# Two of four slots with both halves of a projection as rounded products, and the adding transfers issued a slot later

### Which function is being tuned?

```python
def _attn_ref(q, k, v, agents):                 # q, k, v: 12480 x 128; agents: 49 x 128
    scale = 1.0 / np.sqrt(q.shape[-1])
    def sm(a, b):
        s = scale * (a @ b.transpose(0, 2, 1))
        s = s - s.max(-1, keepdims=True)
        e = np.exp(s)
        return e / (e.sum(-1, keepdims=True) + 1e-09)
    agent_v = sm(agents, k) @ v
    return sm(q, agents) @ agent_v

def _moe_ref(x, w_in, w_out, a, b):             # w_in: 128 x 2048, w_out: 2048 x 128
    h = x @ w_in
    P = a[0] + a[1] * h + a[2] * h**2 + a[3] * h**3
    Q = 1.0 + np.abs(b[0]) * np.abs(h) + np.abs(b[1]) * h**2
    return (P / (Q + 1e-06)) @ w_out

def _moe2_ref(x, w_in, w_out, s, b):
    r = np.maximum(x @ w_in, 0.0)
    return (s * (r * r) + b) @ w_out

# result: _moe2_ref(_moe_ref(_attn_ref(...)))
```

### What does the change do?

`BOTH` grows from `(0,)` to `(0, 2)`: two of four slots now do both chunks as rounded products, so the 45 slots 30, 34, ... 206 do six rounded matmuls in place of one fp32 and three rounded ones. Both of these rings are rounded by VectorE, with 960 columns; the two others are rounded by ScalarE, with 480, as before. The accumulating transfers are issued with `LAG_ACC = 3` at the head of a slot's work on GpSimd, not with `LAG_NEG = 2` behind its square: a transfer that stood behind the square of slot j stands ahead of the square of slot j + 1. To make room, buffers of the attention part are laid into the space of `wout2_sb`, whose load waits for the last use of them.

```diff
@@ -69,6 +69,7 @@
 
 LAG_OUT1 = 4
 LAG_NEG = 2
+LAG_ACC = 3
 LAG_HID2 = 13
 LAG_SQ = LAG_HID2 + 1
 LAG_OUT2 = 15
@@ -84,9 +85,10 @@
 Q_BUFS = 4
 R_BUFS = 4
 G_BUFS = 4
-BOTH = (0,)
+BOTH = (0, 2)
 SINGLES = [b for b in range(G_BUFS) if b not in BOTH]
 PAIR_FROM = 28
+BOTH_STEP = G_BUFS // len(BOTH)
 EVEN_SPLIT_SLOT = 7
 W2_SPLIT_SLOT = 1
 WORK = (U_BUFS + Y_BUFS + Q_BUFS + R_BUFS) * 2 * TILE
@@ -131,16 +133,22 @@
         score_space = sb("score_space", [PB, max(KBLKS, (TILES - 1) * TB), N_AG])
         scores = score_space[:, 0:KBLKS, :]
         q_scored = score_space[0:BLK, 0:(TILES - 1) * TB, :]
-        part_max = sb("part_max", [STACK, KCHUNKS])
         ag_max = sb("ag_max", [STACK, 1])
-        max_diag = sb("max_diag", [STACK, STACK])
-        max_row = sb("max_row", [PB, N_AG])
-        exp_part = sb("exp_part", [PB, EC, N_AG])
-        exp_sum = sb("exp_sum", [PB, N_AG])
         den = sb("den", [STACK, 1])
-        av_sb = sb("av_sb", [STACK, D])
-        fold = sb("fold", [128, N_AG])
-        av_cols = sb("av_cols", [D, 2, LO_ROW])
+        wout2_sb = sb("wout2_sb", [128, CHUNKS, D])
+        scratch = wout2_sb[:].rearrange("p c d -> p (c d)")
+        exp_part = scratch[0:PB, 0:EC * N_AG].rearrange("p (j a) -> p j a", a=N_AG)
+        at_scratch = EC * N_AG
+        max_row = scratch[0:PB, at_scratch:at_scratch + N_AG]
+        exp_sum = scratch[0:PB, at_scratch + N_AG:at_scratch + 2 * N_AG]
+        fold = scratch[:, at_scratch + 2 * N_AG:at_scratch + 3 * N_AG]
+        at_scratch += 3 * N_AG
+        max_diag = scratch[0:STACK, at_scratch:at_scratch + STACK]
+        part_max = scratch[0:STACK, at_scratch + STACK:at_scratch + STACK + KCHUNKS]
+        at_scratch += STACK + KCHUNKS
+        av_sb = scratch[0:STACK, at_scratch:at_scratch + D]
+        av_cols = scratch[0:D, at_scratch + D:at_scratch + D + 2 * LO_ROW].rearrange("p (h a) -> p h a", h=2)
+        q_first = scratch[0:D, at_scratch + D + 2 * LO_ROW:at_scratch + D + 2 * LO_ROW + TILE]
         avT = av_cols[:].rearrange("p h a -> p (h a)")[:, 0:STACK]
         w_in1_sb = sb("w_in1_sb", [D, FF])
         w_in2_sb = sb("w_in2_sb", [D, FF])
@@ -159,13 +167,11 @@
         pair_lo = sb("pair_lo", [128, len(BOTH), 2, TILE], F32R)
         g_neg = sb("g_neg", [128, len(SINGLES), 1, TILE], F32R)
         g_lo = sb("g_lo", [128, len(SINGLES), 1, TILE], F32R)
-        wout2_sb = sb("wout2_sb", [128, CHUNKS, D])
         coef_row = sb("coef_row", [1, 8])
         coef = sb("coef", [128, 8])
         coef_abs = sb("coef_abs", [128, 8])
         coef_den = sb("coef_den", [128, 3])
         bias2 = sb("bias2", [128, 1])
-        q_first = sb("q_first", [D, TILE])
         q_ring = rbuf.rearrange("p r c n -> p r (c n)")
         q_max = sb("q_max", [BLK, TB])
         q_sum = sb("q_sum", [BLK, TB])
@@ -269,7 +275,7 @@
 
         wout1_odd = wout1_sb[:].rearrange("p (o two) d -> p o two d", two=2)[:, :, 1, :]
 
-        wout1_even = wout1_sb[:].rearrange("p (o s two) d -> p o s two d", s=G_BUFS, two=2)[:, :, BOTH[0]:BOTH[-1] + 1, 0, :]
+        wout1_even = wout1_sb[:].rearrange("p (o s two) d -> p o s two d", s=G_BUFS, two=2)[:, :, BOTH[0]:BOTH[-1] + 1:BOTH_STEP, 0, :]
 
         def split_of(first, j, lag):
 
@@ -359,6 +365,7 @@
             load_q(2)
             load_q(3)
             sp.dma_start(w_in2_sb[:], w_in2).then_inc(win2_landed, 16)
+            sp.wait_ge(aw_ready, 4)
             sp.dma_start(wout2_sb[:], w_out2.rearrange("p (c d) -> p c d", c=CHUNKS)).then_inc(wout2_landed, 16)
             for k in range(2):
                 sp.sem_inc(y_stored[k], 16)
@@ -950,6 +957,15 @@
             def slot(at, at2, tile, first, j):
                 p = j % PAIRS
                 next_tile = first // PAIRS + 1 < TILES
+                if is_split(first, LAG_ACC):
+                    gb = (j - LAG_ACC) % G_BUFS
+                    neg, low, c0 = split_of(first, j, LAG_ACC)
+                    pool.wait_ge(*neg_made(tile, j, LAG_ACC))
+                    pool.sem_inc(lo_begun, 1)
+                    pool.wait_ge(g_copied[gb], ring_count(tile, j, LAG_ACC))
+                    pool.sem_inc(lo_next, 1)
+                    nc.gpsimd.dma_start(low.bitcast(F32), neg.bitcast(F32),
+                                        accum_op=ALU.add).then_inc(glo_ready[gb], 16)
                 if runs(first, LAG_SQ):
                     r = rbuf[:, (j - LAG_SQ) % R_BUFS]
                     pool.wait_ge(relu_ready, at(1 - LAG_SQ))
@@ -973,15 +989,6 @@
                     pool.wait_ge(even_hi_ready, 1)
                     pool.wait_ge(u_ready, at(1))
                     nc.gpsimd.tensor_tensor(even_neg_lo[:], even_hi[:].bitcast(F32), wout1_even, ALU.subtract).then_inc(even_neg_lo_ready, 1)
-                if is_split(first, LAG_NEG):
-                    gb = (j - LAG_NEG) % G_BUFS
-                    neg, low, c0 = split_of(first, j, LAG_NEG)
-                    pool.wait_ge(*neg_made(tile, j, LAG_NEG))
-                    pool.sem_inc(lo_begun, 1)
-                    pool.wait_ge(g_copied[gb], ring_count(tile, j, LAG_NEG))
-                    pool.sem_inc(lo_next, 1)
-                    nc.gpsimd.dma_start(low.bitcast(F32), neg.bitcast(F32),
-                                        accum_op=ALU.add).then_inc(glo_ready[gb], 16)
                 if p == Q_SUM_SLOT and next_tile:
                     q_divide(tile(0, 2))
                 if p == Q_SUM_SLOT + 1 and next_tile:
```

### What did one profiled run look like?

One profiled execution on the slowest core, in us unless ns is written; L12 is line 12 of the kernel. 1 busy time (PEld: TensorE's weight loads), 2 busy tenths in 40 slices (PEclk: granted clock), 3 DMA queues, 4 the chain that ended last, 5 costly groups with the idle time before them and its releaser, 6 DMA issues.

```text
span 1191.8 us, 16208 instructions
## 1 busy us (share of the span) xinstructions
PE 1175.8 (99%) x4658; PEld 812.0 (68%) x4658; DVE 1072.0 (90%) x1126; ACT 1079.1 (91%) x1323; POOL 635.2 (53%) x490
## 2 busy tenths in 40 slices
PE   8999999999999999999999999999999999999998
PEld 3776666667667676666766767667676767667665
DVE  3799989999999999999999999999999999999940
ACT  4599989999999999999999999999999999999963
POOL 0121456556646656555665565565566565556565
PEclk9989999999999999999999999999999999999999
DMA  9830024545445444445445445454454554454440
GB/s 372 312 96 9 1 67 100 125 116 133 116 120 128 124 116 123 115 124 129 122 113 132 121 118 131 109 130 116 124 132 107 133 124 115 124 127 123 115 100 17
DMA packets 63043, 144.70 MB, mean 121 GB/s; under 512 B 7144, under 2 KB 47656, under 8 KB 61096
## 3 DMA queue, kind: packets, MB, share of 16 engines
q0 software_dynamic: 27072, 57.27, 27.3%
q1 hardware_dynamic: 35944, 87.09, 19.0%
HBM read 23.42 MB, written 6.39 MB: 25 GB/s over the span
## 4 chain that ended last, share of the span: by engine, by line
PE 77%; DVE 10%; issue 6%; ACT 4%; DMA 3%; DVEq 0%; ACTq 0%; SPq 0%; POOLq 0%
PE acc L616 23%; PE acc L546 8%; PE hid L588 6%; PE hid L590 6%; PE hid L589 6%; PE hid L522 6%; PE hid L523 6%; DVE work L917 3%; DVE work L885 3%; PE acc L559 3%; PE acc L555 3%; PE acc L554 3%; DVE work L899 3%; ACT work L699 1%; PE acc L441 1%
## 5 line engine op out<-in xcount | busy, mean ns | idle before, releaser
L961 POOL TENSOR_TENSOR work<-work 128x960 f32<-128x960 f32 x208 | 370.9, 1783 | 248.5 <-DVE work L917 108.2
L616 PE MATMUL acc<-work,wout_sb 128*128 128x480 f32 x832 | 368.3, 565 | 0.0
L885 DVE TENSOR_TENSOR work<-work,hid 128x960 f32<-128x960 f32 x208 | 238.7, 1148 | 32.6 <-ACT work L699 32.4
L899 DVE SCALAR_TENSOR_TENSOR work<-work,coef_den 128x960 f32<-128x960 f32 x208 | 260.2, 1251 | 0.0
L890 DVE SCALAR_TENSOR_TENSOR work<-work,coef,hid 128x960 f32<-128x960 f32 x208 | 252.5, 1214 | 6.5
L917 DVE SCALAR_TENSOR_TENSOR work<-work,coef 128x960 f32<-128x960 f32 x208 | 251.9, 1211 | 5.9 <-ACT work L732 4.2
L729 ACT ACTIVATE work<-hid 128x960 f32<-128x960 f32 x208 | 204.0, 981 | 33.0 <-PE hid L590 32.2
L616 PEld LDWEIGHTS acc<-work,wout_sb 128*128 128x128 f32 x832 | 157.1, 189 | 102.4 <-issue 89.0
L522 PE MATMUL hid<-q_att,aw_hi 113*128 113x480 f32 x416 | 224.0, 539 | 1.8 <-DVE work L890 1.7
L699 ACT ACTIVATE work<-hid,coef 128x960 f32<-128x960 f32 x208 | 225.3, 1083 | 0.0
L724 ACT ACTIVATE work<-work 128x960 f32<-128x960 f32 x208 | 211.2, 1015 | 2.2 <-DVE work L899 2.2
(11 more groups left out here) (126 smaller groups left out, 1291.0 us busy)
## 6 DMA issues: line engine op xcount, KB each, us to landing
g_lo<-work SPq DMA_DIRECT2D x141, 240.0 KB, 2.7
g_lo<-g_neg POOLq DMA_DIRECT2D x141, 240.0 KB, 3.2
pair_lo<-work SPq DMA_DIRECT2D x45, 480.0 KB, 2.8
pair_lo<-pair_neg POOLq DMA_DIRECT2D x45, 480.0 KB, 4.4
outT<-w_in_sb SPq DMA_DIRECT2D x26, 240.0 KB, 3.4
work<-v SPq DMA_DIRECT2D x6, 1024.0 KB, 8.3
work<-qT SPq DMA_DIRECT2D x12, 480.0 KB, 4.2
work<-kT SPq DMA_DIRECT2D x5, 1024.0 KB, 7.2
```

What stands on the lines that cost most here:

```text
L616: mm = nc.tensor.matmul(acc2[:, 0:TILE], wout2_sb[:, 2 * po + c, :], rbuf[:, (j - LAG_OUT2) % R_BUFS, c, :], start=(po == 0 and c == 0), s ...
L885: nc.vector.tensor_tensor(u, u, h, ALU.mult).then_inc(v_ready, 1)
L899: nc.vector.scalar_tensor_tensor(out=q, in0=y, scalar=B_RATIO, in1=y, op0=ALU.add, op1=ALU.mult).then_inc(den1_ready, 1)
L961: nc.gpsimd.tensor_tensor(r, r, r, ALU.mult).then_inc(sq_ready, 1)
```

### How long did it take before?

| | before |
|---|---|
| time, median of 3 (lowest to highest) | 1194.66 us (1194.55 to 1196.75) |
| profiled execution, time / span | 1193.8 / 1191.8 us |
| PE busy | 1175.8 us, 99% |
| DVE busy | 1072.0 us, 90% |
| ACT busy | 1079.1 us, 91% |
| POOL busy | 635.2 us, 53% |
| granted TensorE clock, mean | 0.996 |
| share of the 16 DMA engines, queue of the accumulating transfers | 27.3% |
| DVE idle before L885, 208 of them, nearly all for ACT L699 | 32.6 us |

### Faster or slower?

Slower: a run takes 6.6% more time than it did.

The changed kernel takes 1274.13 us (median, 1271.16 to 1277.62) beside 1194.92 us, a ratio of 1.066 (95% interval 1.063 to 1.069): 79 us slower. The lines of its code ahead of GpSimd's loop over the slots stand 7 further down: the output products are now L553 to L566, VectorE's rounding L885, its products L892 to L924 and the softmax split L951. In that loop the accumulating transfer is now L967 and the square L977.

The account below looks back on a forecast made before the run. TensorE was taken to bound the kernel: 7 us less matmul time against 44 us of stalls for one late transfer a tile, partly absorbed, gave about +22 us, 1217 us, in a range of 1196 to 1233 us.

Parts of the forecast that it names:

- the place: Third pair's output product, once a tile: TensorE stands for the accumulating transfer issued behind the softmax split's subtraction.
- the size: Whole kernel: about +22 us, between +11 us (all absorbed) and +37 us (nothing absorbed).
- TensorE bounds the kernel and two rounded chunks are 0.15 us cheaper than one: Steady part: TensorE busy 99% of the span; 45 slots x 0.15 is 7 us less, all on the path.
- VectorE's rounding of 960 columns in place of 480 is off the path: The 45 changed slots: VectorE's wider rounding was claimed to be off the path, with no term in the sum.
- the third pair's transfer comes to stand behind the softmax split and makes TensorE wait: Softmax-split slot: transfer lands at 626.9 us, wanted at 624.8; TensorE stands about 2.1 us in 21 tiles, 44 us.
- TensorE waits in one place: Each tile: only one stall was counted, about 2.1 us, for the transfer behind the softmax split.
- VectorE and ScalarE run ahead and absorb up to 1.25 us a tile of the third pair's wait: Softmax-split slot: VectorE's 32.6 us idle over 26 tiles absorbs at most 1.25 us a tile, leaving 0.85 us, 18 us.
- the case of the prediction's sum: One stall a tile, for the transfer behind the softmax split: about 2.1 us in each of 21 tiles before absorption.
- the case that nothing is absorbed: Same stall in full, 2.1 us in each of 21 tiles, 44 us: kernel +37 us.
- the prediction's bounds (0.85 and 2.1 us): TensorE's wait a tile behind the softmax split: 0.85 us with all absorbed, 2.1 us with nothing absorbed.
- The sum: Whole kernel: 44 us of stalls, less what is absorbed, less 7 us of TensorE: +11 to +37, taken as +22 us.
- the buffers laid over each other cost nothing: Attention buffers laid over each other to make room: no cost that the prediction could find.

### Why was the prediction right about the place and wrong about the size?

The main cause of the 79 us: in GpSimd's order two accumulating transfers of each tile now stand behind small operations of the softmax and of the first layer's split, and TensorE waits for both, 1.52 us and 1.68 us in each tile. With all transfers put back behind the square, both rings still paired, the kernel took 1217.4 us in place of 1274.1: 57 us of the 79 hang on the order.

**That TensorE bounds the kernel and two rounded chunks are 0.15 us cheaper than one: right, but swallowed.** In the steady part of the kernel before TensorE was idle 0.06 us a tile. The gain shows where nothing is waited for: in the changed kernel the slot with the seventh pair's product takes 5.09 us for 5.25. But with the transfers at their old place the kernel with the second ring took 1217.4 us against 1196.2, 21 us more and not 7 less. The step that failed here is that VectorE's rounding of 960 columns in place of 480 is off the path. That rounding, 0.66 us in most slots, took 2.1 to 2.7 us beside GpSimd's work in 7 of 14 tiles. With GpSimd's split of the first layer's output cut to 8 of its 480 columns it took at most 0.92 us and the kernel 1207.1 us, so about 10 of the 21 us hang on that. The other 11 us are not settled; small waits for paired transfers are what the trace shows of them.

**That the third pair's transfer comes to stand behind the softmax split and makes TensorE wait: right.** In the changed kernel it is issued when the split is through and lands 4.5 us later, and TensorE waits for it in every tile.

**That TensorE waits in one place: wrong, and the largest term that the prediction lacked.** Its sum put the second pair's transfer at nothing. It stands behind the softmax division and the split of the first layer's output in the same way. TensorE sits idle for it 1.52 us a tile, and the slot takes 1.80 us more than before: 40 us over 22 tiles. With it alone late the kernel took 1231 us in one run, 35 more than the kernel before, and 14 more than with both rings paired and no transfer late, since the small waits behind it then go.

**That VectorE and ScalarE run ahead and absorb up to 1.25 us a tile of the third pair's wait: wrong.** With that transfer alone late, the case of the prediction's sum, TensorE stood 2.5 to 2.7 us in most tiles, more than the 2.1 us that the prediction had for the case that nothing is absorbed (that kernel took 1285 us in its one run, some 33 of them, by an estimate from the granted clock, lost to the lower clock behind this wait). The 1.25 us of VectorE's idle time a tile stayed unused, 32.6 us in the kernel before and 33.5 after: they lie behind the softmax slots, where VectorE waits for ScalarE once a tile, and not between the delay and the transfer. What is ahead of the transfer on VectorE got longer instead. The rounding of 960 columns in this slot takes 0.85 us where that of 480 took 0.60.

**How the two waits act on each other.** The first delays TensorE by 1.8 us, which by itself shelters the second. But the late second transfer also pushes GpSimd's square over VectorE's product of denominators, which takes 2.51 us in every tile; it took 1.6 in most tiles of the kernel before and with the third transfer alone late. Behind that product stand the cast, the softmax split and the late third transfer. So, added up from these rows, of the 2.6 us that TensorE stands for the third transfer alone, 1.8 fall away and 0.9 are added: 1.7, and 1.68 were measured. With the square cut to 16 of its 960 columns in that one slot the product took 1.21 us, 0.4 less than the 1.6: 2.6 less 1.8 less 0.4 is 0.4, and 0.38 were measured, at 1245.5 us for the kernel, 29 us less. That the third wait came out between the prediction's bounds (0.85 and 2.1 us) is luck, of two terms that it did not have.

**The sum.** It gave 2.1 us a tile of waits, less what is absorbed, less 7 us: +11 to +37 us, and a range of 1196 to 1233 us. Measured by slots of a tile, over 22 tiles, were 40 us with the second pair's product (predicted: nothing), 36 with the third's, 4 with the first's and 4 less with the seventh's, 76 in all. The change exceeds its two parts taken alone (31 us for late transfers with one ring, 21 us for the second ring with early ones) by 27 us. Most of these stand at the third pair: a paired transfer lands in 4.4 us and a single one in 3.3, and the wait that adds 0.27 us to the product with a single transfer adds 1.9 with a paired one. That the buffers laid over each other cost nothing was right: with the transfers at their old place and these buffers kept, the fourth softmax split starts within 0.5 us of where it did.

**How the two engines stand in each other's way.** In the trace of the changed kernel the square runs from 744.27 to 746.36 us and VectorE's product from 744.87 to 747.38: it ends 1.0 us after the square, a little less than its own length alone, 1.21 us. So it seems to have waited the square out, not shared with it. The products that read one operand from PSUM keep their means of 1.15 and 1.21 us, and the one beside the start of this square took 1.22. The Trainium skill says this on the page SBUF — State Buffer, section "SBUF: two separate sides": VectorE and GpSimd share one pair of ports under an exclusive lock, held for a whole instruction, and a VectorE operation wants it when it has two inputs in SBUF or runs in a two-port mode. The trace agrees: the product with both inputs in SBUF took 2.51 us, and 1.21 with the square cut short, while those with one input in PSUM were not stretched. The rounding, which has one input, went from 0.66 to 2.66 us; in which mode it runs no run here shows.

### What carries over to other kernels?

When an operation is moved in an in-order queue, list all that now stands ahead of it, in every slot, and what each of those waits for; then look at what the other operations of the queue slide onto. Idle time of a helper engine absorbed nothing here, since it did not lie between the delay and its user. Two delays of one pass need not add: the first moves the engine that would have waited at the second, and also what runs beside what, so each has to be measured alone and both together. A product that is cheaper on the bound engine is a gain only if its inputs (here a rounding twice as wide and a transfer 1.1 us longer) still arrive in time in the tightest slot, not on average.

### What did the runs show of the hardware that was not expected?

- VectorE's rounding of 960 columns takes 0.66 us in most slots and up to 2.66 us when it starts behind an accumulating transfer's issue that is followed by two other GpSimd operations. In the trace this shows as busy time of VectorE, not as a wait.
- With one idle stretch of TensorE a tile, of about 2.6 us, the granted clock fell behind 10 of 13 of them, to about 0.65 of full speed in the stretches of 5 us behind the one shown; behind three (2.43 to 2.56 us) it stayed at 1.00. Two idle stretches of about 1.6 us, some 7 us apart, left it at 1.00 in every tile. So one wait cost more (1285 us, one run) than two shorter ones (1274 us).
- An accumulating transfer of 960 columns lands 4.4 us after its issue (median of every kernel here), one of 480 columns in 3.2 to 3.3 us.
